# Turning q and p in 32x32 squares on VectorE in the last eight attention units of an attention and two-layer kernel

## The diff under test

For the last eight units, q is loaded by 32x32 squares (packets of 128 bytes) and turned by one VectorE transpose, so that TensorE transposes only k. Queries are handled in six chunks of 96 for both heads at once. The keys of a row are held as three blocks of 32, 32 and 8 in a row of 96, p is turned by one VectorE transpose of its squares, and it is read by the products from there. So these take at most 32 keys each: three groups of queries (`g`, at partitions 0, 32, 64), in each three blocks of keys that add up in PSUM, in each two heads. For that v is copied to the three groups of partitions by nine DMAs. The stores of x, the loads and the waits between the engines follow. The parts left out place tiles, drop the old branches and add semaphores.

```diff
@@ -45,6 +45,12 @@
 NS_A = 3
 QT_PART_AT = (0, 2)
 ROWS = NS * SP
+SQUARE = 32
+QS = 3 * SQUARE
+CHUNKS = S // QS
+KEY_BLOCKS = (SQUARE, SQUARE, SP - 2 * SQUARE)
+KEYS = len(KEY_BLOCKS) * SQUARE
+X_BANKS = (0, 1, 4)
 HALF = S // 2
...
-        pmax_one = place("pmax_one", [SROW, 2, NS], F32)
-        den_one = place("den_one", [SROW, 2, NS], F32)
-        pT_one = place("pT_one", [SP, 2, S], F32)
-        prob_one = [place("prob_one0", [SROW, NS, SP + 1], F32), None]
+        pmax_one = place("pmax_one", [QS, 2, CHUNKS], F32)
+        den_one = place("den_one", [QS, 2, CHUNKS], F32)
+        prob_one = place("prob_one", [QS, 2, CHUNKS, KEYS], F32)
+        p_squares = place("p_squares", [QS, 2, CHUNKS, KEYS], F32)
+        v_rep = place("v_rep", [QS, len(KEY_BLOCKS), 2, HD], F32)
+        kT_one = place("kT_one", [P, SP], F32)
         end_of_all = max(at[0], at_of["scratch"] + 3 * TB * 4)
         at[0] = at_of["z"]
-        qT_one = place("qT_one", [P, S], F32)
-        prob_one[1] = place("prob_one1", [SROW, NS, SP + 1], F32)
-        kT_one = place("kT_one", [P, SP], F32)
...
@@ -531,10 +530,18 @@
         def banks_free(v):
 
             first = {0: (shifted, 2 * FIRST), 1: (p_copied, 2 * LATE),
-                     SHARED: (p_copied, 2 * UNITS), SHARED + 1: (x_stored, UNITS)}
+                     SHARED: (x_stored, UNITS), SHARED + 1: (x_stored, UNITS)}
             if v in first:
                 return first[v]
             return spent(v - 2 if v < SHARED else v - 4)
+
+        def load_squares(eng, u):
+
+            for h in range(2):
+                for e in range(2):
+                    first = (2 * h + e) * SQUARE
+                    eng.dma_start(qT_one[first:first + SQUARE, :].rearrange("t (n x) -> t n x", x=SQUARE),
+                                  q_squares[u, h, e]).then_inc(q_one_loaded, 16)
...
@@ -562,8 +569,7 @@
             def load_shared(u):
 
                 sp.dma_start(k_in(u), k_src[u]).then_inc(k_one_loaded, 16)
-                for h in range(2):
-                    sp.dma_start(q_in(u)[:, :, h, :], q_src[u, h]).then_inc(q_one_loaded, 16)
+                load_squares(sp, u)
                 sp.dma_start(v_in(u), v_src[u]).then_inc(v_one_loaded, 16)
 
...
@@ -747,7 +752,7 @@
             def shared_values(t):
 
                 u, r, old, _ = turn_of(t)
-                if r == 1 and old and u - 1 > FIRST:
+                if r == 0 and old and u - 1 > FIRST:
                     pool_values(u - 1)
 
...
@@ -909,38 +914,70 @@
                 if i in FILL_HI_AT[::2]:
                     fill_hi_piece(0, FILL_HI_AT.index(i))
 
-            def load_shared_qk(u):
+            def copy_k(u):
+
+                act.wait_ge(qk_transposed, u + 1)
+                act.wait_ge(scored, 2 * u)
+                nc.scalar.activation(kT_one[:, :], ps[:, 1, K_COL:K_COL + SP], ACT.Copy).then_inc(qk_copied[0], 1)
+
+            def exp_pair(u):
+
+                act.wait_ge(shifted, 2 * u + 2)
+                nc.scalar.activation(prob_keys, prob_keys, ACT.Exp, scale=SCALE).then_inc(exped, 2)
+
+            def spread_x(u):
+
+                pair, (first, at) = unit(u) % PAIRS, cuts(u)
+                act.wait_ge(attended, u + 1)
+                for a, b in (at[0:2], at[1:3]):
+                    rows = x_rows(pair, first + a, b - a).rearrange("p (i g t) -> p g i t", g=3, t=SQUARE)
+                    cols = slice(a // QS * SQUARE, b // QS * SQUARE)
+                    for g, banks in ((slice(0, 2), ps[:, 0:2, cols]), (slice(2, 3), ps[:, X_BANKS[2]:X_BANKS[2] + 1, cols])):
+                        last = nc.scalar.activation(rows[:, g, :, :], banks.rearrange("p g (i t) -> p g i t", t=SQUARE),
+                                                    ACT.Copy, scale=1.0 / POOL)
+                last.then_inc(x_stored, 1)
+
+            def load_shared_k(u):
 
                 act.wait_ge(qk_transposed, u)
                 act.dma_start(k_in(u), k_src[u]).then_inc(k_one_loaded, 16)
-                for h in range(2):
-                    act.dma_start(q_in(u)[:, :, h, :], q_src[u, h]).then_inc(q_one_loaded, 16)
+
+            def load_shared_q(u):
+
+                act.wait_ge(scored, 2 * u)
+                load_squares(act, u)
+
+            def repeat_v(u):
+
+                act.wait_ge(v_pooled, len(V_BY_POOL) + u - FIRST + 1)
+                act.wait_ge(attended, u)
+                for b, n in enumerate(KEY_BLOCKS):
+                    for g in range(QS // SQUARE):
+                        act.dma_start(v_rep[g * SQUARE:g * SQUARE + n, b, :, :], v_one[b * SQUARE:b * SQUARE + n, :, 0:HD]
+                                      ).then_inc(v_rep_loaded, 16)
 
             def load_shared_v(u):
 
-                act.wait_ge(attended, u)
+                act.wait_ge(v_rep_loaded, 16 * 9 * (u - FIRST))
                 act.dma_start(v_in(u), v_src[u]).then_inc(v_one_loaded, 16)
 
             def shared_turn(t):
 
                 u, r, old, new = turn_of(t)
-                if r == 0:
+                if r == 0 and new:
+                    copy_k(u)
+                    if u + 1 < UNITS:
+                        load_shared_k(u + 1)
+                elif r == 1:
+                    if new:
+                        exp_pair(u)
                     if old:
-                        copy_p(u - 1, 0)
-                    if new:
-                        copy_qk(u)
-                        if FIRST < u < UNITS - 1:
-                            load_shared_qk(u + 1)
-                elif r == 1:
+                        repeat_v(u - 1)
+                elif r == 2:
                     if old:
-                        copy_p(u - 1, 1)
-                    if new:
-                        if u == FIRST:
-                            load_shared_qk(u + 1)
-                        for h in range(2):
-                            exp_scores(u, h)
-                elif old:
-                    store_x(u - 1)
+                        spread_x(u - 1)
+                    if new and u + 1 < UNITS:
+                        load_shared_q(u + 1)
                     if new and u > FIRST:
                         load_shared_v(u)
 
...
-                highest = pmax_of(u, h).unsqueeze(2).broadcast_to([SROW, NS, SP])
-                nc.vector.tensor_tensor(prob_of(u, h), scores_of(u, h), highest, ALU.subtract).then_inc(shifted, 1)
+            def shared_scores():
+                return ps[0:QS, 4:6, 0:CHUNKS * SP].rearrange("p h (i s) -> p h i s", i=CHUNKS)
+
+            def take_max(u):
+
+                dve.wait_ge(scored, 2 * u + 2)
+                nc.vector.tensor_reduce(pmax_one[:, :, :], shared_scores(), AX_X, ALU.max).then_inc(maxed, 2)
+
+            def shift(u):
+
+                dve.wait_ge(maxed, 2 * u + 2)
+                wait(dve, p_turned, u - FIRST)
+                highest = pmax_one[:, :, :].unsqueeze(3).broadcast_to([QS, 2, CHUNKS, SP])
+                nc.vector.tensor_tensor(prob_one[:, :, :, 0:SP], shared_scores(), highest, ALU.subtract).then_inc(shifted, 2)
+
+            def turn_q(u):
+
+                dve.wait_ge(q_one_loaded, 16 * 4 * (u - FIRST + 1))
+                nc.vector.transpose(qT_one[:, :], qT_one[:, :]).then_inc(q_turned, 1)
+
+            def turn_p(u):
+
+                dve.wait_ge(prob_ready, u + 1)
+                if u > FIRST:
+                    dve.wait_ge(attended, u)
+                nc.vector.transpose(p_squares[:, :, :, :].rearrange("p h i s -> p (h i s)"),
+                                    prob_one[:, :, :, :].rearrange("p h i s -> p (h i s)")).then_inc(p_turned, 1)
...
                 dve.wait_ge(prob_ready, u)
                 if u == FIRST:
-                    dve.wait_ge(eps_ready, 3)
-                for h in range(2):
-                    last = nc.vector.tensor_reduce(den_one[:, h, :], prob_rows(u, h), AX_X, ALU.add)
-                last.then_inc(den_step, 1)
+                    dve.wait_ge(eps_ready, 2)
+                nc.vector.tensor_reduce(d, prob_one[:, :, :, 0:SP + 1].rearrange("p h i s -> p (h i) s"), AX_X, ALU.add
+                                        ).then_inc(den_step, 1)
                 dve.wait_ge(den_step, 2 * u + 1)
                 nc.vector.reciprocal(d, d).then_inc(den_step, 1)
                 dve.wait_ge(den_step, 2 * u + 2)
-                for h in range(2):
-                    last = nc.vector.tensor_tensor(prob_of(u, h), prob_of(u, h),
-                                                   den_one[:, h, :].unsqueeze(2).broadcast_to([SROW, NS, SP]), ALU.mult)
-                last.then_inc(prob_ready, 1)
+                nc.vector.tensor_tensor(prob_keys, prob_keys, d.unsqueeze(2).broadcast_to([QS, 2 * CHUNKS, SP]), ALU.mult
+                                        ).then_inc(prob_ready, 1)
 
             def shared_turn(t):
 
-                u, r, _, new = turn_of(t)
-                if r == 1 and new:
-                    for h in range(2):
-                        take_max(u, h)
```

(129 more changed lines are left out.)

20 lines of the change are left out of this document (4 added, 16 removed).

## The computation

```python
# attention: B, H, S, D = 4, 8, 576, 64
k_p = k.reshape(B, H, 72, 8, D).mean(axis=3)
v_p = v.reshape(B, H, 72, 8, D).mean(axis=3)
scores = np.matmul(q, k_p.transpose(0, 1, 3, 2)) / np.sqrt(D)
attn = np.exp(scores - scores.max(-1, keepdims=True))
attn = attn / (attn.sum(-1, keepdims=True) + 1e-09)
x = np.matmul(attn, v_p)                  # to 2304 x 512
# layer 1: h = x @ w_in; 0 below -1, (h + 1)**2 / 4 between, h above 1; @ w_out
# layer 2: h = y @ w_in2; max(h, 0) + log1p(exp(-|h|)); @ w_out2
```

## Where the time went without the edit

| what | value |
|---|---|
| median of 3 runs | 817.9 us (817.3, 817.9, 832.15) |
| profiled execution, its own time | 817.74 us |
| its span | 815.9 us |
| TensorE matmul, busy in the span | 805.7 us (99%) |
| VectorE busy | 501.1 us (61%) |
| ScalarE busy | 417.9 us (51%) |
| GpSimd busy | 325.5 us (40%) |
| chain that ended last | PE 92%; DMA 1%; POOL 1%; ACTq 1% |

### Profiler output for the unedited kernel

How to read it: one execution, slowest core, us unless ns; L and a number is a source line. 1 busy time by engine, 2 the same in 40 slices (tenths; PEclk the granted TensorE clock), 3 DMA queues, 4 the chain that set the end, 5 groups by cost and what they waited for, 6 DMA issues and landing times.

```text
span 815.9 us, 12829 instructions
## 1 busy us (share of the span) xinstructions
PE 805.7 (99%) x4990; PEld 783.8 (96%) x4990; DVE 501.1 (61%) x585; ACT 417.9 (51%) x687; POOL 325.5 (40%) x317
## 2 busy tenths in 40 slices
PE   9999999999999999999999999999999999999998
PEld 8679999999999999999999999999999899999998
DVE  4966575552233397768798873333334788778763
ACT  4976665564445454434364654444445543544431
POOL 6867786665546530000010287667775300000000
PEclk9999999999999999999999999999999999999999
DMA  8947675674464797465560036665668997745844
GB/s 195 208 106 237 193 230 187 209 235 155 158 213 163 252 388 288 160 243 191 188 225 2 1 136 229 227 213 203 205 231 289 394 410 219 239 166 210 223 118 79
DMA packets 127805, 167.63 MB, mean 205 GB/s; under 512 B 56576, under 2 KB 116352, under 8 KB 123136
## 3 DMA queue, kind: packets, MB, share of 16 engines
q1 hardware_dynamic: 81640, 155.89, 55.7%
q10 hardware_dynamic: 46104, 10.92, 6.2%
HBM read 96.01 MB, written 70.78 MB: 204 GB/s over the span
## 4 chain that ended last, share of the span: by engine, by line
PE 92%; DMA 1%; POOL 1%; ACTq 1%; DVE 0%; issue 0%; ACT 0%; DVEq 0%
PE ps L1782 42%; PE ps L1706 25%; PE ps L1722 22%; PE ps L1653 1%; DMA v_raw<-in_v_dram 1%; PE ps L1608 1%; PE ps L1633 1%; ACTq L1077 1%; PE ps L1582 0%; POOL v_raw L713 0%; PE ps L1806 0%; DVE xs L1311 0%; POOL W L769 0%; POOL v_raw L716 0%; ACT y_out L1086 0%
## 5 line engine op out<-in xcount | busy, mean ns | idle before, releaser
L1782 PE MATMUL ps<-xs,Tm 128*128 128x384 f32 x1968 | 342.1, 334 | 2.0 <-DVE xs L1311 1.9
L1782 PEld LDWEIGHTS ps<-xs,Tm 128*128 128x128 f32 x1968 | 341.1, 188 | 2.6 <-DVE xs L1311 2.2
L1706 PE MATMUL ps<-xs,W 128*128 128x384 f32 x1152 | 207.7, 337 | 0.7 <-POOL W L769 0.7
L1706 PEld LDWEIGHTS ps<-xs,W 128*128 128x128 f32 x1152 | 198.5, 188 | 5.8 <-issue 4.1
L971 ACT ACTIVATE xs<-ops 128x768 fp32r<-128x768 f32 (+1 forms) x149 | 112.4, 824 | 156.6 <-PE ps L1782 150.9
L1311 DVE TENSOR_TENSOR xs<-ops,xs 128x768 fp32r<-128x768 f32 (+1 forms) x149 | 132.6, 950 | 0.5 <-ACT xs L971 0.4
L781 POOL TENSOR_TENSOR ops<-ops 128x384 f32<-128x384 f32 x48 | 63.1, 1314 | 135.7 <-DVE ops L1355 80.5
L1722 PE MATMUL ps<-Xo_t,Wo 128*128 128x384 f32 x576 | 108.3, 335 | 0.8 <-DVE u L1376 0.7
L1355 DVE SCALAR_TENSOR_TENSOR ops<-ps,t_a 128x768 f32<-128x768 f32 x48 | 45.9, 956 | 99.6 <-ACT t_a L989 97.6
L1722 PEld LDWEIGHTS ps<-Xo_t,Wo 128*128 128x128 f32 x576 | 100.4, 188 | 1.7 <-DVE u L1376 1.0
L987 ACT ACTIVATE t_a<-ps 128x768 f32<-128x768 f32 x48 | 39.1, 814 | 92.5 <-PE ps L1706 92.5
(11 more groups left out here) (108 smaller groups left out, 744.8 us busy)
## 6 DMA issues: line engine op xcount, KB each, us to landing
gops<-ops SPq DMA_DIRECT2D x48, 1344.0 KB, 6.0
ops<-gops SPq DMA_DIRECT2D x36, 1536.0 KB, 6.6
w_raw<-in_moe_w_in_dram SPq DMA_DIRECT2D x16, 512.0 KB, 7.0
t_raw<-in_moe_w_out_dram SPq DMA_DIRECT2D x6, 1024.0 KB, 12.0
X<-gops SPq DMA_DIRECT2D x11, 384.0 KB, 6.6
out_dram<-y_out ACTq DMA_DIRECT2D x88, 48.0 KB, 2.2
k_raw<-in_k_dram SPq DMA_DIRECT2D x8, 288.0 KB
q_raw<-in_q_dram SPq DMA_DIRECT2D x16, 144.0 KB, 6.1
```

The source lines that it names most:

```text
L1706: last = mm(banks[:, tb, :], W[:, slot, part, c, f * P:(f + 1) * P], x[:, x_part, at:at + TB], start=c == 0 and s == 0, stop=c == KC - 1 a ...
L1782: last = mm(banks[:, d, :], t[:, part, j, d * P:(d + 1) * P], g[:, g_part, at * TB:(at + 1) * TB], start=at == 0 and s == 0, stop=at == JJ ...
```

## On the chip

New time over old: 1.0961, so slower.

The changed kernel took 904.44 us (median of 4 runs, 895.5 to 912.22) against 818.7 us before; the ratio is 1.0961, with a 95% interval of 1.0908 to 1.1014. Some executions of either kernel fall in a slower state with a lower granted clock, and the ratio compares only the others (898.18 and 895.5 us after). The prediction was 828 us, within 816 to 846.

A forecast was written before the change was run, and what follows sets the result against it. TensorE was taken to bound the last eight units (busy 20.00 of 20.00 us): fewer transposes, more scores and products, net +1.2 us a unit, +9.6 us in all, plus 1 us for held-back evictions; 828 us, range 816 to 846.

The forecast's parts named there:

- TensorE's own work in eight units: TensorE time of the last eight units: net +1.2 us a unit, +9.6 us in all.
- I add little for it, 1 us: Allowance of 1 us in the last eight units for held-back evictions, from VectorE's in-order work, q's packets or v's copies.
- late q: q loaded in packets of 128 bytes could hold back evictions that free PSUM; no size of its own, inside 1 us.
- three risks as one: VectorE's in-order work, q in 128-byte packets and the nine copies of v could delay evictions; 1 us together.
- VectorE's added work: VectorE per shared unit: two square transposes, about 2.1 us, and 20% more softmax elements, about 1 us.
- the softmax steps: VectorE's softmax work per shared unit: 20% more elements, about 1 us more.
- near 17 us busy of 20: VectorE's busy time in the shared-unit stretch after the change, up from 13.89 of 20.00 us.
- The products of p and v: TensorE, per shared unit: 36 records of 192 columns, 3.36 us by columns, +2.24 us over 1.12 us.
- The rule of columns: Sizing products of p and v on TensorE by columns: 6,912 against 2,304, three times 1.12 us, 3.36 us.
- The transposes: TensorE, per shared unit: 16 of 17 removed, about 1.36 us saved, less 0.1 us or so for k's.
- the scores: TensorE, per shared unit: 24 records in place of 20, +0.23 us on 1.17 us.
- the strongest counter-case of the prediction: Not slower: 32-row products take 2 us a unit or less, nothing stalls; 816 us or below; no separate chance.

## Review

### Why the prediction was wrong

The forecast was 828 us, about 10 us more than before, of which 9.6 us from TensorE's own work in eight units and 1 us for everything that the other engines might hold back; measured was 904.44 us. The main cause is the nine DMAs that copy v to three groups of partitions in each of the last eight units. They are issued by ScalarE, and such an issue holds its queue for 0.66 us at the median and never under 0.61 us, with 32 rows or 8, 6.46 us for nine. They stand in program order ahead of the next eviction from PSUM and behind a late v, and TensorE needs their data. It sat idle for 52.4 us in all ahead of the products of p and v, and ran at half its clock behind that. With the copies made in the first of the eight units only, the kernel took 828.1 us; with the nine DMAs turned into nine ScalarE copies, 843.2 us; with eighteen half-sized DMAs, 951.6 us.

Point by point:

- "I add little for it, 1 us", for held-back evictions, late q and the nine copies, is the step that failed: the stage lost 54.6 us of idle time, 52.4 of them ahead of the products of p and v. The prediction had no term for the engine that issues the copies. The timeline before had rows for such a price, the issues on ScalarE's queue of one unit (k, then the two of q):

```profile
118.91 0.31 ACTq L915 DMA_DIRECT2D k_one<-in_k_dram  x1
119.25 0.59 ACTq L917 DMA_DIRECT2D q_one<-in_q_dram  x1
119.88 0.65 ACTq L917 DMA_DIRECT2D q_one<-in_q_dram  x1
```

Nine times 0.6 us is 5.4 us, longer than one long product (4.3 us), on the engine that has to empty PSUM once in each of them; and v itself could only be copied when it was loaded and pooled.
- It named three risks as one and ranked none. Late q was the harmless one: VectorE did wait 31.0 us for the squares of q, but with q loaded once the kernel still took 895.6 us. VectorE's added work was not the cause either. Its two transposes took 0.78 and 1.37 us, 2.15 against 2.1 forecast; the softmax steps, forecast at 1 us more, kept VectorE busy for 4.5 us a unit against 5.0 before. (The forecast of near 17 us busy of 20 added one unit's work to 20 us, where a unit takes 16.78; it should have been 17.6.)
- The clock had no place in the prediction. Behind an idle time of 5.77 us the granted clock was 0.50 (1.2 GHz), the products took 3.53 us instead of 1.90, and the long product behind them 7.05 instead of 4.27 us. The Trainium skill ("TensorE: Matmul & The Clock Gate", section "What's actually happening") says that the engine's clock is gated to half when it has been idle and released by activity; the trace agrees, with 0.50 behind 5.77 us of idle time and 1.00 again in the next turn.
- By the two traces, instructions taken from start to start, the 81.0 us of the stage are made up so: idle time 54.6 us; the products of p and v at the lower clock, 28.2 us against 15.2 at 1.90 us each, 13.0 us; the long products 19.2 us (217.3 against 198.1 us), most of it in those behind the idle times; less 5.7 us of TensorE work saved. These are not separate causes: filling the wait with 28 matmuls a unit kept the products at the upper clock in six units of eight, and won only about 11 us. Each unit went round the loop of products, load of v, pooling, issues and landing either way, 25.59 us in the one followed above, where a unit took 16.78 us before.
- The products of p and v were sized at 3.36 us, by three times the columns, and measured 1.90 us at the upper clock. (That they took 3.53 us in the changed kernel is the lower clock, not a hit.) The rule of columns failed: 36 records of 192 columns took 53 ns each, and with the three groups of partitions in turn 32 ns each (1.14 us in all). The Trainium skill ("TensorE: Matmul & The Clock Gate", "Part 3: Packing small matmuls — row/col tiling") says that small matmuls at different tile positions run concurrently in the array, and that a weight load overlaps matmuls under way only when their row groups differ; the traces agree, with 1.90 against 1.14 us, though the second order changes the PSUM banks too.
- The transposes saved 1.50 us a unit (1.26 forecast), and the scores took 1.17 us for 24 records, as they had for 20 (1.40 forecast). With the waits removed a unit takes 16.11 us against 16.78 before, a saving of 0.67 us where +1.2 us was forecast. So the strongest counter-case of the prediction, cheap products and no stalls, was right on the products and wrong on "no stalls".

How the loop opens is shown by four runs. The DMAs alone made early, with the next v loaded right behind them, gave 878.8 us; copies by ScalarE alone 843.2 us; both together 818.9 us, equal to the kernel before (ratio 0.9994, 0.9978 to 1.0011); and with the products ordered by key blocks 812.6 us, ratio 0.9921 (0.9902 to 0.9941), less than both by under 1%. The idea of the change wins a little; its way of spreading v lost 80 us.

Left open: how the price of a DMA divides between its issue and its landing, and whether issuing the nine DMAs from another engine's queue would have done as well, which wasn't tried.

### What to carry to other kernels

Count the small DMAs that a compute engine issues, not their bytes: give each the issue time that the timeline shows for that engine's queue, and put the sum in line with the engine's evictions and with what waits for the data. A block of 32 rows by 128 elements was moved between groups of partitions by one ScalarE copy in 0.31 us, half the time that its DMA took to issue, and nothing had to land.
When TensorE bounds a stage, look for the first wait that a change can put into it: waits of 4 to 9 us had half the clock behind them here, while five of six waits of 0.6 to 2.0 us left the products at 1.90 us. And when small products lie in different groups of 32 partitions, let the groups take turns. A long wait of an engine that isn't the bottleneck (VectorE's 31.0 us for q) proves nothing: take it away and see.

### What the runs showed of the hardware

- The issue of a DMA between partitions on ScalarE's queue took 0.61 us at least and 0.66 us at the median, for blocks of 32 rows and of 8 together; DMAs of half the size took 0.54 and 0.61 us: nearly fixed, not by rows or bytes. Other issues on that queue took from 0.31 us (a load of k or v) to 4.51 us (a load of v at a DMA share of 0.91).
- ScalarE copied blocks of 32x128 and of 8x128 from one group of 32 partitions to another in 0.31 us each.
- Products that waited for small copies between partitions started 1.2 us behind the last issue on idle DMA engines (share 0.05) and 5.6 us behind it at a DMA share of 0.92, each seen in one unit.
- 36 records of 192 columns on 32 or 8 rows took 1.90 us in one order and 1.14 us in another, at the same clock (1.00).
